# Attention, four experts and a gated layer on one core: token chunks of 384, four of them, in place of three of 512

## The chip, the core and the metric

The kernel runs on one core of one Trainium2 chip. The metric is the device time in microseconds of one execution. "PE" is the matmul engine TensorE, "PEld" its weight loads, "DVE" VectorE, "ACT" ScalarE, "POOL" GpSimd and "SP" the engine that issues most DMAs.

## What is computed

Three stages in a row, all in float32. Shapes are after the slash.

```python
# q, k, v / (2, 8, 768, 64)
k_sum = k.reshape(B, H, nb, 32, D).max(axis=3)         # 24 block keys per head
v_sum = v.reshape(B, H, nb, 32, D).mean(axis=3)
scores = concat([where(|i - j| < 16, scale * q @ k.T, -1e9), scale * q @ k_sum.T + log(32)])
x = softmax(scores) @ concat([v, v_sum])               # heads side by side: x / (1536, 512)

p = domain_probs / (domain_probs.sum(-1, keepdims=True) + 1e-9)      # / (1536, 4)
x = sum over e in 0..3 of p[:, e:e+1] * (relu(x @ w1[e]) @ w2[e])    # w1 / (512, 1024), w2 / (1024, 512)

h = x @ w_in                                           # / (512, 2048)
out = (h * sigmoid(1.702 * h)) @ w_out                 # / (2048, 512)
```

## The kernel before

**Stages.** The attention runs first, over 24 groups of four query tiles (`group`, `slot`), a software pipeline written out slot by slot. It leaves x with features on partitions, as `x_hi` and `x_lo`. Then come six parts: parts 0 to 3 are the four experts, parts 4 and 5 the two halves (1,024 hidden columns each) of the second layer. The prediction calls parts 4 and 5 the second layer.

**Three matmuls for one.** A value is split into a rounded half (`_hi`, type fp32r) and the rest (`_lo`), and `three` (lines 759 to 763) adds hi x hi, lo x hi and hi x lo into one PSUM bank. So each product costs three matmuls, each with its own load of 128 x 128 weights.

**A chunk.** A part goes over the 1,536 tokens in NCH chunks of CHUNK tokens, three of 512. `chunk` (line 800) does for each of the 8 hidden tiles f: `up(f)`, 4 x 3 matmuls that contract the 512 features into bank `h_bank(f)` with the tokens moving; then `down(f - 2)`, which adds hidden tile f - 2 into the four banks `ps_y`. In the experts' down the weights are stationary and the tokens move, for NY = 4 tiles of output features. In the second layer's down (`tokens_out`) tokens are stationary and the 512 output features move, so that the result has tokens on partitions: one `ps_y` bank for each tile of 128 tokens, four in a chunk. A call of `up` or `down` is called a block: 12 matmuls. A chunk is 16 blocks, and its first down comes after three ups.

**What the other engines do in a chunk.** In the experts ACT makes h_hi (`relu`, line 489) from the bank of up, DVE makes h_lo (`relu_low`, line 626), and down(f) waits for that (`hlo_done`). At the end of a chunk DVE multiplies the four `ps_y` banks by the expert's probabilities into `y_tmp` (`weigh`, line 646) and POOL adds them to `x_acc` (`accumulate`, line 391). In the second layer the chain is longer: ACT sigmoid (`gate`, line 495), DVE product (`gate_low`, line 634), ACT h_hi (line 498), DVE h_lo (line 637); at a chunk's end DVE copies or adds the banks into `o_acc` (lines 695 and 703), and SP stores them after the last part. The sigmoid's `sig` and `gated` share memory with `y_tmp`, so the second layer's first gate waits for accumulations. x of the second layer is split chunk by chunk (`x2_hi` on ACT, `x2_lo` on POOL).

**Weights.** SP loads a tile of weights (512 KB, up and down of one f) into one of four stages; ACT rounds it into `w_hi` (`split_hi`, line 473), POOL makes `w_lo` (`split_lo`, line 365). There is one set of weights, so the next part's tiles 0 to 4 are split during the part's last chunk, each after the tile it replaces was used, and tiles 5 to 7 once the chunk's last down is done (`y_done`). On POOL they stand behind the chunk's accumulations.

**Start of the layers.** In the last twelve attention slots PE also issues half an `up` block each (EARLY = 6 tiles of chunk 0, lines 819 to 823), so this work lies between attention matmuls.

## Time and profile before

| | us |
|---|---|
| median of two runs | 878.65 |
| lowest, highest | 876.49, 880.81 |
| span of the profiled execution, first to last instruction | 878.4 |

The page gives no time of its own for the profiled execution beside its span; the two runs are timed apart from it. The span is cut as follows: attention alone until 68.25 us, attention with early tiles until about 107.8 us, then layer chunks. Each chunk after the first lasts 43.52 us; chunk 1 starts at 135.06, part 4 (second layer) at 613.78 and the last chunk ends at 874.90.

How to read it: a matmul's record reaches from the start of its reading to a modelled end, so records of neighbours overlap; the distance between two starts is the time that one costs. In the windows view the numbers after the window are its length, the busy times of PE, PEld, DVE, ACT and POOL with their counts, the granted clock (1.00 is 2.4 GHz, 0.50 is 1.2 GHz), the DMA share and GB/s. The timeline merges neighbours of one line; "x8" is eight instructions, and the second number is from the first one's start to the last one's end.

### The profile page before, as it was taken

Reading aid. Unit: us, or ns where it says so; the run is one execution under the profiler, and the core shown is the slowest. Engines: PE = TensorE matmul, PEld = TensorE weight load, DVE = VectorE, ACT = ScalarE, POOL = GpSimd, SP = SyncE. Lnnn points to the kernel's source line nnn. Section 1 sums busy time; section 2 is a strip of 40 time slices with the busy share of each in tenths; the row PEclk is TensorE's granted clock in tenths of the full one; section 3 lists DMA queues with packets and bytes.
Section 4 is the critical chain, followed back from the end, with each engine's and each line's share of the span. In section 5 each row is a group of like instructions: output and inputs, shape, how many; then the busy total and the mean of one; then the engine's idle time right before and its main releaser. Section 6 shows DMA issues by size and latency. Waiting matters only on the chain.

```text
span 878.4 us, 11397 instructions
## 1 busy us (share of the span) xinstructions
PE 855.3 (97%) x4224; PEld 709.1 (81%) x4224; DVE 248.8 (28%) x582; ACT 222.3 (25%) x494; POOL 226.6 (26%) x155
## 2 busy tenths in 40 slices
PE   5779999999999999999999999999999999999998
PEld 4668888888888888888888888888888888888886
DVE  4875412121212121212121211112333333333333
ACT  3665611112201012201022202032512133312121
POOL 2345712034502034502034502227510023300000
PEclk9999999999999999999999999999999999999999
DMA  9996350002200002200002200003200002010101
GB/s 213 234 227 150 110 213 0 1 5 97 90 1 0 0 24 96 72 0 0 0 24 96 72 0 0 0 0 119 73 0 0 0 24 72 1 48 0 48 0 48
DMA packets 41400, 47.34 MB, mean 54 GB/s; under 512 B 14944, under 2 KB 32416, under 8 KB 41248
## 3 DMA queue, kind: packets, MB, share of 16 engines
q1 hardware_dynamic: 39168, 45.94, 18.4%
q10 hardware_dynamic: 2208, 1.08, 0.6%
q8 instruction: 14, 0.23, 0.1%
q14 instruction: 10, 0.08, 0.0%
HBM read 42.76 MB, written 3.17 MB: 52 GB/s over the span
## 4 chain that ended last, share of the span: by engine, by line
PE 94%; DMA 4%; ACT 1%; DVE 0%; SPq 0%; issue 0%; ACTq 0%; POOL 0%; DVEq 0%; POOLq 0%
PE bank L761 30%; PE bank L762 30%; PE bank L763 30%; DMA v_win<-v_win 3%; PE bank L738 2%; PE bank L753 1%; PE bank L719 1%; DMA v_raw<-v_rows 1%; PE bank L729 1%; ACT prob L442 1%; SPq L269 0%; ACTq L456 0%; POOL q_bd L344 0%; ACT v_win L452 0%; DVE k_max L563 0%
## 5 line engine op out<-in xcount | busy, mean ns | idle before, releaser
L761 PE MATMUL bank<-x_hi,w_hi 128*128 (+1 forms) x576 | 225.7, 392 | 0.0
L762 PE MATMUL bank<-x_hi,w_lo 128*128 (+1 forms) x576 | 224.4, 390 | 0.0
L763 PE MATMUL bank<-x_lo,w_hi 128*128 (+1 forms) x576 | 224.2, 389 | 0.0
L626 DVE SCALAR_TENSOR_TENSOR h_lo<-bank,h_hi 128x512 fp32r<-128x512 f32 x96 | 66.4, 691 | 356.4 <-ACT h_hi L489 356.4
L761 PE MATMUL bank<-h_hi,w_hi 128*128 128x512 f32 x384 | 149.4, 389 | 0.0
L763 PE MATMUL bank<-h_lo,w_hi 128*128 128x512 f32 x384 | 149.4, 389 | 0.0
L762 PE MATMUL bank<-h_hi,w_lo 128*128 128x512 f32 x384 | 149.4, 389 | 0.0
L365 POOL TENSOR_TENSOR w_lo<-stage,w_hi 128x1024 fp32r<-128x1024 f32 x40 | 96.8, 2437 | 162.2 <-ACT w_hi L473 162.2
L489 ACT ACTIVATE h_hi<-bank 128x512 fp32r<-128x512 f32 x96 | 56.9, 592 | 313.9 <-PE bank L763 313.9
L391 POOL TENSOR_TENSOR x_acc<-x_acc,y_tmp 128x512 f32 (+1 forms) x48 | 60.5, 1297 | 262.1 <-DVE y_tmp L646 262.1
L761 PEld LDWEIGHTS bank<-x_hi,w_hi 128*128 128x128 f32 x576 | 108.1, 188 | 23.5 <-issue 0.8
L763 PEld LDWEIGHTS bank<-x_lo,w_hi 128*128 128x128 f32 x576 | 108.3, 188 | 22.5
L762 PEld LDWEIGHTS bank<-x_hi,w_lo 128*128 128x128 f32 x576 | 108.3, 188 | 22.1
L761 PEld LDWEIGHTS bank<-h_hi,w_hi 128*128 128x128 f32 x384 | 72.1, 188 | 15.0
L763 PEld LDWEIGHTS bank<-h_lo,w_hi 128*128 128x128 f32 x384 | 72.1, 188 | 15.1
L762 PEld LDWEIGHTS bank<-h_hi,w_lo 128*128 128x128 f32 x384 | 72.0, 188 | 14.9
L761 PE MATMUL bank<-w_hi,h_hi 128*128 128x512 f32 x192 | 74.7, 389 | 0.0
L762 PE MATMUL bank<-w_hi,h_lo 128*128 128x512 f32 x192 | 74.7, 389 | 0.0
L763 PE MATMUL bank<-w_lo,h_hi 128*128 128x512 f32 x192 | 74.7, 389 | 0.0
L473 ACT ACTIVATE w_hi<-stage 128x1024 fp32r<-128x1024 f32 x40 | 41.3, 1056 | 124.8 <-PE bank L763 124.8
L634 DVE TENSOR_TENSOR y_tmp<-bank,y_tmp 128x512 f32<-128x512 f32 x48 | 33.1, 690 | 119.8 <-ACT y_tmp L495 119.8
L495 ACT ACTIVATE y_tmp<-bank 128x512 f32<-128x512 f32 x48 | 28.5, 594 | 125.3 <-PE bank L763 125.3
(48 smaller groups left out, 601.7 us busy)
## 6 DMA issues: line engine op xcount, KB each, us to landing
stage<-weights SPq DMA_DIRECT2D x48, 512.0 KB, 3.3
v_win<-v_rows SPq DMA_DIRECT2D x8, 480.0 KB, 4.8
k_raw<-k_t SPq DMA_DIRECT2D x8, 384.0 KB, 6.4
q_bd<-q_t SPq DMA_DIRECT2D x16, 192.0 KB, 6.0
v_raw<-v_rows SPq DMA_DIRECT2D x8, 384.0 KB, 7.9
p_bc<-p_rows SPq DMA_DIRECT2D x1, 3072.0 KB, 9.9
out<-p_bc SPq DMA_DIRECT2D x12, 256.0 KB, 2.0
v_win<-v_win ACTq DMA_DIRECT2D x8, 132.0 KB
```

The lines of the kernel that those rows point to most:

```text
L365: nc.gpsimd.tensor_tensor(w_lo[:, f, :], stage[:, f % NSTAGE, :], w_hi[:, f, :].bitcast(F32), ALU.subtract).then_inc(wlo_done, 1)
L391: nc.gpsimd.tensor_tensor(at, at, y_tmp[:, d, :], ALU.add).then_inc(acc_done, 1)
L442: last = nc.scalar.activation(prob[:, k % 3, t, :], masked[:, k % 2, t, :], ACT.Exp, bias=neg_max[:, k % 2, t:t + 1], scale=-1.0, accum_ou ...
L473: nc.scalar.activation(w_hi[:, f, :], stage[:, f % NSTAGE, :], ACT.Copy).then_inc(whi_done, 1)
L489: nc.scalar.activation(h_hi[:, f % NH, :], h_bank(cc, f)[:], ACT.Relu).then_inc(hhi_done, 1)
L495: nc.scalar.activation(sig[:, f % 2, :], h_bank(cc, f)[:], ACT.Sigmoid, scale=1.702).then_inc(sig_done, 1)
L626: nc.vector.scalar_tensor_tensor(h_lo[:, f % NH, :], h_bank(cc, f)[:], 0.0, h_hi[:, f % NH, :].bitcast(F32), ALU.max, ALU.subtract).then_i ...
L634: nc.vector.tensor_tensor(gated[:, f % 2, :], h_bank(cc, f)[:], sig[:, f % 2, :], ALU.mult).then_inc(gated_done, 1)
L738: last = nc.tensor.matmul(ps_v[KW:KEYS, 0:P], cst[:, at:at + NBLK], v_raw[:, u % 2, t, :], start=(t == 0), stop=(t == SEQ // P - 1))
L761: nc.tensor.matmul(dst, w_h, a_h, start=first, stop=False)
L762: nc.tensor.matmul(dst, w_l, a_h, start=False, stop=False)
L763: return nc.tensor.matmul(dst, w_h, a_l, start=False, stop=last)
```

## The change

CHUNK becomes 384 and NCH with it 4. The tiles keep their layout and PSUM its banks; matmuls, ACT, DVE and POOL instructions whose long side is the tokens use columns 0 to 383 of a bank. The second layer's down has NT = 3 token tiles in a chunk in place of four, so three `ps_y` banks and three steps of `y_done` and `y_taken`; `y_before` counts them. Its first chunk stands outside the loop, because it has to wait until all of the experts' results are taken. The unrolled chunks on ACT become loops over c in Python with one chunk more.

```diff
-CHUNK = 512
+CHUNK = 384
 NCH = TOK // CHUNK
...
+NT = CHUNK // P
...
+        def y_before(cc, tokens_out):
+
+            return NT * cc + (NY - NT) * NCH * EXPERTS if tokens_out else NY * cc
...
-            for c in range(NCH):
-                for t in range(NY):
-                    n = NY * c + t
-                    sp.wait_ge(y_taken, NY * NCH * (PARTS - 1) + n + 1)
+            for c in range(NCH):
+                for t in range(NT):
+                    n = NT * c + t
+                    sp.wait_ge(y_taken, y_before(NCH * (PARTS - 1) + c, True) + t + 1)
...
-                nc.scalar.activation(h_hi[:, f % NH, :], h_bank(cc, f)[:], ACT.Relu).then_inc(hhi_done, 1)
+                nc.scalar.activation(h_hi[:, f % NH, :], h_bank(cc, f)[:, 0:CHUNK], ACT.Relu).then_inc(hhi_done, 1)
...
             e = EXPERTS - 1
             chunk(relu, NCH * e)
-            chunk(relu, NCH * e + 1, x2_chunk=0)
-            chunk(relu, NCH * e + 2, part=e, x2_chunk=1)
+            for c in range(1, NCH - 1):
+                chunk(relu, NCH * e + c, x2_chunk=c - 1)
+            chunk(relu, NCH * e + NCH - 1, part=e, x2_chunk=NCH - 2)
             e += 1
             act.wait_ge(acc_done, NY * NCH * EXPERTS - 2)
-            chunk(gate, NCH * e, x2_chunk=2)
-            chunk(gate, NCH * e + 1)
-            chunk(gate, NCH * e + 2, part=e)
+            chunk(gate, NCH * e, x2_chunk=NCH - 1)
+            for c in range(1, NCH - 1):
+                chunk(gate, NCH * e + c)
+            chunk(gate, NCH * e + NCH - 1, part=e)
...
-                    nc.vector.tensor_tensor(y_tmp[:, d, :], ps_y[d][:], w, ALU.mult).then_inc(y_taken, 1)
+                    nc.vector.tensor_tensor(y_tmp[:, d, :], ps_y[d][:, 0:CHUNK], w, ALU.mult).then_inc(y_taken, 1)
...
-                for t in range(NY):
-                    dve.wait_ge(y_done, NY * cc + t + 1)
-                    dst = o_cols[:, bass.ds((NY * c + t) * DM, DM)]
+                for t in range(NT):
+                    dve.wait_ge(y_done, y_before(cc, True) + t + 1)
+                    dst = o_cols[:, bass.ds((NT * c + t) * DM, DM)]
...
-                    last = three(h_bank(cc, f)[:], w_hi[:, f, w], w_lo[:, f, w],
+                    last = three(h_bank(cc, f)[:, 0:CHUNK], w_hi[:, f, w], w_lo[:, f, w],
                                  x_hi[:, kt, at], x_lo[:, kt, at], kt == 0, kt == KT - 1)
...
-                for d in range(NY):
-                    if f == 0:
-                        wait_count(pe, y_taken, NY * (cc - 1) + d + 1)
+                for d in range(NT if tokens_out else NY):
+                    if f == 0 and tokens_out == 2:
+                        pe.wait_ge(y_taken, y_before(cc, False))
+                    elif f == 0:
+                        wait_count(pe, y_taken, y_before(cc - 1, tokens_out) + d + 1)
...
-                        last = three(ps_y[d][:], w_hi[:, f, w_d], w_lo[:, f, w_d],
+                        last = three(ps_y[d][:, 0:CHUNK], w_hi[:, f, w_d], w_lo[:, f, w_d],
                                      h_hi[:, f % NH, :], h_lo[:, f % NH, :], f == 0, f == FT - 1)
...
-            with pe.Fori(0, NCH) as c:
+            pe.wait_ge(x2lo_done, KT)
+            chunk(EXPERTS, 0, tokens_out=2)
+            with pe.Fori(1, NCH) as c:
                 pe.wait_ge(x2lo_done, KT * c + KT)
                 chunk(EXPERTS, c, tokens_out=True)
```

**Where instructions stand.** On PE in the chunk loop of expert 0, the end of an up block (moving `x_hi`, `x_lo`) and the start of a down block (moving `h_hi`, `h_lo`), before:

```order
540 L761 MATMUL bank2<-x_hi,w_hi 128x512
541 L762 MATMUL bank2<-x_hi,w_lo 128x512
542 L763 MATMUL bank2<-x_lo,w_hi 128x512
543 L782 REGISTER_ALU
544 L246 ISA
545 L761 MATMUL bank4<-h_hi,w_hi 128x512
546 L762 MATMUL bank4<-h_hi,w_lo 128x512
547 L763 MATMUL bank4<-h_lo,w_hi 128x512
```

And the same place now:

```order
540 L769 MATMUL bank2<-x_hi,w_hi 128x384
541 L770 MATMUL bank2<-x_hi,w_lo 128x384
542 L771 MATMUL bank2<-x_lo,w_hi 128x384
543 L790 REGISTER_ALU
544 L251 ISA
545 L769 MATMUL bank4<-h_hi,w_hi 128x384
546 L770 MATMUL bank4<-h_hi,w_lo 128x384
547 L771 MATMUL bank4<-h_lo,w_hi 128x384
```

The order is the same; both kinds of block have 384 moving columns, and the loop turns four times instead of three.

On PE at the end of a down block of the second layer, where the weights move and the tokens are stationary; banks 4 to 7 are `ps_y`, banks 0 to 3 take the ups. Before:

```order
855 L761 MATMUL bank6<-w_hi,h_hi 128x512
856 L762 MATMUL bank6<-w_hi,h_lo 128x512
857 L763 MATMUL bank6<-w_lo,h_hi 128x512
858 L761 MATMUL bank7<-w_hi,h_hi 128x512
859 L762 MATMUL bank7<-w_hi,h_lo 128x512
860 L763 MATMUL bank7<-w_lo,h_hi 128x512
861 L761 MATMUL bank2<-x_hi,w_hi 128x512
862 L762 MATMUL bank2<-x_hi,w_lo 128x512
863 L763 MATMUL bank2<-x_lo,w_hi 128x512
```

Now:

```order
843 L769 MATMUL bank5<-w_hi,h_hi 128x512
844 L770 MATMUL bank5<-w_hi,h_lo 128x512
845 L771 MATMUL bank5<-w_lo,h_hi 128x512
846 L769 MATMUL bank6<-w_hi,h_hi 128x512
847 L770 MATMUL bank6<-w_hi,h_lo 128x512
848 L771 MATMUL bank6<-w_lo,h_hi 128x512
849 L769 MATMUL bank3<-x_hi,w_hi 128x384
850 L770 MATMUL bank3<-x_hi,w_lo 128x384
851 L771 MATMUL bank3<-x_lo,w_hi 128x384
```

The down block ends with bank 6, so it has 9 matmuls in place of 12, still of 512 columns; the up behind it has 384.

On ACT at the step from the experts to the second layer (the last relu, the three late weight splits, the table load for the sigmoid, the first gates). Before:

```order
165 L489 ACTIVATE h_hi<-bank 128x512
166 L473 ACTIVATE w_hi<-stage 128x1024 x3
167 L495 ACT_TABLE_LOAD
168 L495 ACTIVATE y_tmp<-bank 128x512
169 L498 ACTIVATE h_hi<-y_tmp 128x512
```

Now:

```order
167 L494 ACTIVATE h_hi<-bank 128x384
168 L478 ACTIVATE w_hi<-stage 128x1024 x3
169 L500 ACT_TABLE_LOAD
170 L500 ACTIVATE y_tmp<-bank 128x384
171 L503 ACTIVATE h_hi<-y_tmp 128x384
```

The splits keep their 1,024 columns and their place ahead of the gate; the gate's instructions are shorter.

## Rows read from the trace of the kernel before

**Rows 1.** The page's head and its first part, busy times.
```profile
span 878.4 us, 11397 instructions
PE 855.3 (97%) x4224; PEld 709.1 (81%) x4224; DVE 248.8 (28%) x582; ACT 222.3 (25%) x494; POOL 226.6 (26%) x155
```

**Rows 2.** The page's fourth part, the chain that ended last.
```profile
PE 94%; DMA 4%; ACT 1%; DVE 0%; SPq 0%; issue 0%; ACTq 0%; POOL 0%; DVEq 0%; POOLq 0%
PE bank L761 30%; PE bank L762 30%; PE bank L763 30%; DMA v_win<-v_win 3%; PE bank L738 2%; PE bank L753 1%; PE bank L719 1%; DMA v_raw<-v_rows 1%; PE bank L729 1%; ACT prob L442 1%; SPq L269 0%; ACTq L456 0%; POOL q_bd L344 0%; ACT v_win L452 0%; DVE k_max L563 0%
```

**Rows 3.** The page's fifth part: matmul groups; columns: busy us, mean ns of one.
```profile
L761 PE MATMUL bank<-x_hi,w_hi 128*128 (+1 forms) x576 | 225.7, 392 | 0.0
L761 PE MATMUL bank<-h_hi,w_hi 128*128 128x512 f32 x384 | 149.4, 389 | 0.0
L761 PE MATMUL bank<-w_hi,h_hi 128*128 128x512 f32 x192 | 74.7, 389 | 0.0
```

**Rows 4.** Windows: us; PE, PEld, DVE, ACT, POOL busy; clock. Last: sum of 68.25 to 106.34.
```profile
135.06:178.58 43.52, 43.52 (x194) 36.04 (x192) 8.04 (x13) 4.78 (x8) 4.90 (x5) 1.00 0.00 0
613.78:657.30 43.52, 43.52 (x194) 36.04 (x193) 15.28 (x21) 15.95 (x24) 17.32 (x11) 1.00 0.11 37
831.38:874.90 43.52, 43.52 (x193) 35.85 (x191) 13.80 (x21) 9.85 (x16) 0.00 (x0) 1.00 0.06 24
...
sum 38.09, PE 38.09 PEld 31.72 DVE 20.92 ACT 26.58 POOL 22.52; mean PE 3.46 PEld 2.88 DVE 1.90 ACT 2.42 POOL 2.05
```

**Rows 5.** Timeline of PE and PEld inside a chunk; columns: start, us.
```profile
200.34 0.39 PE L761 MATMUL bank<-x_hi,w_hi 128*128 x1
200.56 0.39 PE L762 MATMUL bank<-x_hi,w_lo 128*128 x1
...
200.34 0.19 PEld L762 LDWEIGHTS bank<-x_hi,w_lo 128*128 128x128 f32 x1
200.57 0.19 PEld L763 LDWEIGHTS bank<-x_lo,w_hi 128*128 128x128 f32 x1
```

**Rows 6.** Timeline of PE and PEld, plain f32 matmuls of one attention slot.
```profile
70.24 0.27 PE L719 MATMUL bank<-k_win,q_bd 128*128 128x120 f32 x1
...
70.24 1.05 PE L719 MATMUL bank<-k_win,q_bd 128*128 128x120 f32 x8
71.13 0.60 PE L729 MATMUL bank<-cst,prob 128*120 128x128 f32 x4
...
70.25 0.86 PEld L719 LDWEIGHTS bank<-k_win,q_bd 128*128 128x128 f32 x7
```

**Rows 7.** Timeline of ACT, DVE and POOL where the second layer begins.
```profile
613.98 2.96 ACT L473 ACTIVATE w_hi<-stage 128x1024 fp32r<-128x1024 f32 x3 [6.62 <-PE bank L763]
616.95 1.28 ACT L495 ACT_TABLE_LOAD   x1
618.25 0.60 ACT L495 ACTIVATE y_tmp<-bank 128x512 f32<-128x512 f32 x1
619.60 0.63 ACT L498 ACTIVATE h_hi<-y_tmp 128x512 fp32r<-128x512 f32 x1 [0.76 <-DVE y_tmp L634]
...
620.27 0.72 DVE L637 TENSOR_TENSOR h_lo<-y_tmp,h_hi 128x512 fp32r<-128x512 f32 x1 [0.70 <-ACT h_hi L498]
622.29 1.51 DVE L637 TENSOR_TENSOR h_lo<-y_tmp,h_hi 128x512 fp32r<-128x512 f32 x1 [0.70 <-ACT h_hi L498]
...
613.03 5.05 POOL L391 TENSOR_TENSOR x_acc<-x_acc,y_tmp 128x512 f32<-128x512 f32 x4 [3.67 <-DVE y_tmp L646]
618.03 8.02 POOL L365 TENSOR_TENSOR w_lo<-stage,w_hi 128x1024 fp32r<-128x1024 f32 x3
```

**Rows 8.** Groups of ACT and DVE by line and form; columns: busy us, mean ns.
```profile
L489 ACT ACTIVATE h_hi<-bank 128x512 fp32r<-128x512 f32 x96 | 56.9, 592 | 313.9 <-PE bank L763 313.9
L473 ACT ACTIVATE w_hi<-stage 128x1024 fp32r<-128x1024 f32 x40 | 41.3, 1056 | 124.8 <-PE bank L763 124.8
...
L607 DVE TENSOR_TENSOR x_lo<-bank,x_hi 128x256 fp32r<-128x256 f32 x24 | 9.9, 413 | 2.3 <-ACT x_hi L468 2.2
```

More of the change, by code:

```diff
@@ L332, in _ @@
             for c in range(NCH):
-                for t in range(NY):
-                    n = NY * c + t
-                    sp.wait_ge(y_taken, NY * NCH * (PARTS - 1) + n + 1)
+                for t in range(NT):
+                    n = NT * c + t
+                    sp.wait_ge(y_taken, y_before(NCH * (PARTS - 1) + c, True) + t + 1)
                     sp.dma_start(out[n * P:(n + 1) * P, :], o_acc[:, n, :]).then_inc(out_done, 16)
-            sp.wait_ge(out_done, 16 * NY * NCH)
+            sp.wait_ge(out_done, 16 * NT * NCH)
         @block.gpsimd
@@ L494, in gate @@
                 act.wait_ge(h_done, FT * cc + f + 1)
-                nc.scalar.activation(sig[:, f % 2, :], h_bank(cc, f)[:], ACT.Sigmoid, scale=1.702
+                nc.scalar.activation(sig[:, f % 2, :], h_bank(cc, f)[:, 0:CHUNK], ACT.Sigmoid, scale=1.702
                                      ).then_inc(sig_done, 1)
@@ L517, in chunk @@
                 if part is not None:
-                    act.wait_ge(y_done, NY * (cc + 1))
+                    act.wait_ge(y_done, y_before(cc + 1, isinstance(cc, int) and cc >= NCH * EXPERTS))
                     for f in range(FT - 3, FT):
@@ L537, in _ @@
                 relu(0, f)
-            chunk(relu, 1)
-            chunk(relu, 2, part=0)
+            for c in range(1, NCH - 1):
+                chunk(relu, c)
+            chunk(relu, NCH - 1, part=0)
             with act.Fori(1, EXPERTS - 1) as e:
@@ L545, in _ @@
             chunk(relu, NCH * e)
-            chunk(relu, NCH * e + 1, x2_chunk=0)
-            chunk(relu, NCH * e + 2, part=e, x2_chunk=1)
+            for c in range(1, NCH - 1):
+                chunk(relu, NCH * e + c, x2_chunk=c - 1)
+            chunk(relu, NCH * e + NCH - 1, part=e, x2_chunk=NCH - 2)
             e += 1
             act.wait_ge(acc_done, NY * NCH * EXPERTS - 2)
-            chunk(gate, NCH * e, x2_chunk=2)
-            chunk(gate, NCH * e + 1)
-            chunk(gate, NCH * e + 2, part=e)
+            chunk(gate, NCH * e, x2_chunk=NCH - 1)
+            for c in range(1, NCH - 1):
+                chunk(gate, NCH * e + c)
+            chunk(gate, NCH * e + NCH - 1, part=e)
             with act.Fori(NCH * (PARTS - 1), NCH * PARTS) as cc:
@@ L625, in relu_low @@
                 dve.wait_ge(hhi_done, FT * cc + f + 1)
-                nc.vector.scalar_tensor_tensor(h_lo[:, f % NH, :], h_bank(cc, f)[:], 0.0,
+                nc.vector.scalar_tensor_tensor(h_lo[:, f % NH, :], h_bank(cc, f)[:, 0:CHUNK], 0.0,
                                                h_hi[:, f % NH, :].bitcast(F32), ALU.max, ALU.subtract
@@ L633, in gate_low @@
                 dve.wait_ge(sig_done, n + 1)
-                nc.vector.tensor_tensor(gated[:, f % 2, :], h_bank(cc, f)[:], sig[:, f % 2, :], ALU.mult
+                nc.vector.tensor_tensor(gated[:, f % 2, :], h_bank(cc, f)[:, 0:CHUNK], sig[:, f % 2, :], ALU.mult
                                         ).then_inc(gated_done, 1)
@@ L699, in _ @@
                     gate_low(cc, f)
-                for t in range(NY):
-                    dve.wait_ge(y_done, NY * cc + t + 1)
-                    dst = o_cols[:, bass.ds((NY * c + t) * DM, DM)]
+                for t in range(NT):
+                    dve.wait_ge(y_done, y_before(cc, True) + t + 1)
+                    dst = o_cols[:, bass.ds((NT * c + t) * DM, DM)]
                     nc.vector.tensor_tensor(dst, ps_y[t][:], dst, ALU.add).then_inc(y_taken, 1)
@@ L819, in _ @@
                 if slot >= EARLY_SLOT:
-                    pe.wait_ge(xlo_done, GROUPS * (KT - 1) + CHUNK // (GT * QT))
+                    pe.wait_ge(xlo_done, GROUPS * (KT - 1) + -(-CHUNK // (GT * QT)))
                     f, half = divmod(slot - EARLY_SLOT, 2)
```

## Prediction

> **What bounds the kernel now.** I read the page from the top. The busy line has PE at 97% of the span and every other compute engine below 30% [rows 1]; the chain that ended last is 94% PE, and its three big entries are the lines 761 to 763, where the helper `three` issues its matmuls [rows 2]. So the question is what one of these matmuls costs and how many there are. The groups give the number per line: 576 in up, 384 in the experts' down, 192 in the second layer's down [rows 3]. Times three lines that is 1,728 + 1,152 + 576 = 3,456, each with 512 moving columns and a weight load of its own.
>
> The busy column can't price them: the mean of one is 389 ns, and 3,456 of those are more than the whole span, because the records overlap. The price is the distance from start to start. A chunk has 8 x (12 + 12) = 192 matmuls, and whole chunks last 43.52 us in both layers, with PE busy throughout and the clock at 1.00, the upper of its levels, 2.4 GHz [rows 4]. That is 226.67 ns each, as the starts 0.22 to 0.23 us apart in the timeline say [rows 5]. All waits of PE inside the chunks are hidden. Streaming 512 columns at 2.4 GHz takes 213.33 ns, so 13.33 ns of each step is something else. What that something is decides this case, since the change leaves the streamed columns alone and makes more, shorter matmuls.
>
> **The change, part by part.**
>
> *Count.* Up and the experts' down move token columns, so their matmuls get 384 columns and become 4/3 as many: (1,728 + 1,152) x 4/3 = 3,840. The second layer's down has tokens as the stationary side and 512 model columns moving: 3 token tiles in each of four chunks, 12 as before, so its 576 matmuls stay as they are. 960 more matmuls, 960 more weight loads, the same columns.
>
> *The price of a 384-column matmul* is in no row. From below: 160 ns of streaming plus the smallest surplus that any row shows. A plain f32 matmul of 128 columns follows its neighbour by (0.60 - 0.27) / 3 = 0.11 us [rows 6], which is two cycles a column (106.7 ns) and 2 to 3 ns more; that gives 162.5. From above: 226.67, the 512-column step itself. Between these lie two readings of the 13.33 ns. If they belong to the instruction, the step is 160 + 13.33 = 173.33. If they belong to the columns (544 cycles for 512, one in sixteen lost, for instance because four-byte operands are fed at the full rate, which the plain f32 rows don't ask for), it is 170.0. I take 173.33, because each step has exactly one change of weights to which a loss of 32 cycles could belong, while a loss by columns needs a feed that is a little too slow. The rows don't tell the two apart, as every matmul of this type has the same length.
>
> The weight load is not in the way. A load's record is 0.19 us long [rows 5], longer than 160 ns, but in the attention slots seven loads of 128 columns lie in 0.86 us: (0.86 - 0.19) / 6 = 0.112 us apart, with matmuls between them (1.05 - 0.27) / 7 = 0.111 us apart [rows 6]. Loads overlap in their records; one per 0.112 us can be had, and the new step asks for one per 0.173.
>
> Sum: 3,840 x 173.33 = 665.6 us and 576 x 226.67 = 130.6 us, together 796.2. Before: 3,456 x 226.67 = 783.4. Cost 12.8 us; by the bounds -28.8 (at 162.5) to +217.6 (at 226.67, 960 more of them).
>
> *A page's rule on this price.* The row says 226.67 ns for 512 columns [rows 4]. The Trainium skill, "TensorE: Matmul & The Clock Gate", section "Back-to-back issue gap", gives columns / 2.4 + 2.5 ns for an isolated one: 215.8 for 512, which the trace contradicts by 11 ns. An estimate by that page for 384 is 162.5, and with the rest of the sum as it stands 849.9 + 1.5 = 851.4 us.
>
> *Chunk boundaries.* A block of twelve up matmuls shrinks from 2.72 to 2.08 us, and PE reaches the first down of a chunk three blocks after the chunk starts: 8.16 us before, 6.24 now. What that down needs (ACT's h_hi, DVE's h_lo of tile 0) does not all shrink. Two kinds of boundary matter.
> Between experts ACT first splits the last three weight tiles, 2.96 us together [rows 7], which the change doesn't touch, then makes one relu tile of 0.48 us (0.592 for 512, 1.056 for 1,024 [rows 8], so 0.91 ns a column), and DVE follows with 0.55 (0.413 for 256 [rows 8] and 0.69 to 0.72 for 512 [rows 7]). With handovers that is done some 4.3 us after the chunk starts: hidden, 1.9 us to spare.
> Into the second layer there is more [rows 7]. The chunk starts at 613.78. ACT splits until 616.95, loads its table until 618.25, makes the sigmoid, DVE the product, ACT h_hi (from 619.60), DVE h_lo (620.27 + 0.72 = 620.99). That is 7.21 us in, and PE wants it at 8.16: 0.95 us of cover. Now: 3.13 us until the splits are done, 1.28 table, 0.48, 0.55, 0.51 and the handovers bring h_lo to its start at 6.1 us and, 0.6 long, to its end at 6.7. PE wants it at 6.24, so at least 0.45 us is exposed. It can be more: the same instruction took 1.51 us at 622.29 while POOL was in its run of three w_lo tiles, 8.02 us from 618.03. POOL gets to that run after four accumulations (5.05 us before [rows 7], three quarters of it now, 3.8), so it is in the middle of it at 6.1. I take 1.4 us in all, once. Behind the waiting down stand the rest of the chunk and everything after it on PE, so it is paid in full.
> At the boundary into the kernel's last part the same sum without table load and accumulations ends near 5.4 us, or 6.2 with a collision: about the 6.24 at hand. I put 0.1 us on it. Terms from both: 0 to 3 us, taken 1.5.
>
> *The early tiles.* Twelve half tiles of chunk 0 stand between attention instructions. In the stretch that holds eleven of them PE is busy all 38.09 us, while ACT is at 26.58 and DVE at 20.92 [rows 4]. Each of them now has 6 x 128 fewer columns, 0.32 us less; 3.8 us of streaming moves behind the attention. PE has the work either way, so it costs nothing as long as PE stays the bound in those slots. ACT at 70% is the next one there. If its chain took over in every slot, the 3.8 us would be lost. I take 0, nearest to the row.
>
> *Other engines.* ACT, DVE and POOL make 4/3 as many, shorter instructions with one fixed part each. They have 43.52 us for 15.28 to 17.32 us of work in the heaviest window [rows 4]; hidden. POOL's x_lo of one chunk more stands ahead of the weight tiles, but the tiles are due only at the next chunk. Register work and branches of one loop turn more lie in PE's lead. SP's stores keep size and number, and the end of the kernel after the last matmul is the same.
>
> Sum: 12.8 + 1.5 = 14.3 us. The profiled span is 878.4 us against a median of 878.65, so nothing lies between the two worth a term. Forecast 878.65 + 14.3 = 893 us.
>
> **The rivals.**
> *The loss goes with the columns.* 3,840 x 170.0 + 130.6 = 783.4, the same as before; there remain the 1.5 us at the boundaries: 880.2 us. For it: 43.52 us is 17/16 of the streaming time to the last digit, and the plain f32 rows, at half the feeding rate, have almost no surplus [rows 6]. Against it: the change of weights once per step would have to cost nothing.
> *The weight load becomes the bound.* If this type's matmul waited for the recorded end of its load, each step would be at least 0.19 us, since the load starts with the matmul before it [rows 5]. It decides from the point where streaming is shorter than 0.19 us: 384 columns are, 512 are not. 3,840 x 0.19 = 729.6, plus 130.6, less 783.4, plus 1.5: 957 us, slower by 9%. Against it: the loads 0.112 us apart [rows 6], though those are plain f32. The Trainium skill, "Perfetto Trace Analysis", section "Identifying the Most-Contended Engine", tells the reader to judge TensorE's headroom by the share of LDWEIGHTS records and not of matmuls. That share is 81% now [rows 1] and would be near 100% with 960 more, which by that rule speaks against the change; the overlapping load records speak against the rule.
> *Only the full 512 columns lose.* If shorter matmuls have the small surplus of the plain f32 rows, the step is 162.5 and the time 851.4 us, faster by 3%.
> *More waits than counted.* The instruction cost as forecast, and in addition most of the early slots' 3.8 us or a second collision of DVE with POOL: 896.5 to 900 us.
>
> **How the numbers follow.** Fixed loss 0.50, loss by columns 0.31, more waits 0.08, weight load 0.06, only full width 0.05. The range is 878 to 898: it holds the first two and part of the fourth, and leaves out the weight load, the full-width case and the worst of the waits. A change of 2% (17.6 us; about what a measurement of this kernel tells from none) is at 861 and 896. Faster: 0.05. Slower: 0.06 from the weight load, 0.05 from more waits and 0.03 from the forecast's own upper end, 0.14. Same: 0.81.
>
> **What would show it.** In the profile of the changed kernel: an expert's chunk window of 192 matmuls lasting 33.28 us (173.33 ns each) if the loss is fixed, 32.64 if it goes with the columns, 31.2 if only full width loses, 36.5 if the load is the bound. In the second layer 96 x 173.33 + 72 x 226.67 = 32.96 us. One idle stretch on PE of 0.5 to 2.5 us, 6.2 us into the first chunk of the second layer, with h_lo as releaser; none between experts. The slots of the early tiles PE-bound as now, each about 0.3 us shorter. I am wrong if an expert chunk is outside 32 to 34 us, or if PE waits in every chunk.

## The result and the profile after

The changed kernel took 897.22 us (two runs, 897.19 and 897.24) against 878.65 before (876.49 to 880.81): 1.0201 times as long, 95% interval 1.0166 to 1.0236. The forecast was 893 us, in a range of 878 to 898.

The head of the page after, its busy line and the first line of the chain that ended last answer to [rows 1] and [rows 2]:

```profile
span 895.2 us, 13843 instructions
PE 872.8 (97%) x5184; PEld 836.2 (93%) x5184; DVE 264.3 (30%) x662; ACT 234.2 (26%) x562; POOL 228.6 (26%) x175
...
PE 93%; DMA 3%; ACT 1%; DVE 1%; issue 1%; SPq 0%; ACTq 0%; POOL 0%; DVEq 0%; POOLq 0%
```

PE's matmuls went from 4,224 to 5,184: 960 more, as counted. Its share stayed at 97%, so the time is in the matmuls and not in new idleness. The groups of matmuls of line 769, which is the first of the three of `three` now (columns: busy us, mean ns of one, idle before them), answer to [rows 3]:

```profile
L769 PE MATMUL bank<-x_hi,w_hi 128*128 (+1 forms) x768 | 258.3, 336 | 0.0
L769 PE MATMUL bank<-h_hi,w_hi 128*128 128x384 f32 x512 | 171.0, 334 | 0.0
L769 PE MATMUL bank<-w_hi,h_hi 128*128 128x512 f32 x192 | 75.0, 391 | 2.5 <-DVE h_lo L645 2.5
```

768 and 512 in place of 576 and 384, the 192 of the second layer's down unchanged, and a releaser where there was none: DVE's h_lo. The windows of one chunk of the experts, the first of the second layer and one of the last part (us; PE, PEld, DVE, ACT, POOL busy; clock) answer to the single rows of [rows 4]:

```profile
155.76:189.04 33.28, 33.28 (x193) 33.28 (x193) 6.45 (x13) 3.94 (x8) 3.93 (x5) 1.00 0.00 0
...
621.68:657.52 35.84, 33.56 (x169) 30.23 (x169) 13.74 (x20) 13.81 (x24) 14.82 (x11) 1.00 0.18 59
...
791.68:825.04 33.36, 33.36 (x170) 30.30 (x169) 10.98 (x20) 8.13 (x16) 0.00 (x0) 1.00 0.06 24
```

An expert chunk is 192 x 173.33 ns to the last digit. The second layer, forecast at 32.96, has 33.36 where PE never waits, and its first chunk 35.84 with PE busy for 33.56 of it.

**Where the 16.8 us between the spans went.** Between the end of chunk 0 and the last matmul lie 17 chunks before, 17 x 43.52 = 739.84 us, and in the changed kernel 15 of the experts and 8 of the second layer, from 122.48 to 891.76: 769.28 us. That is 15 x 33.28 + 8 x 32.96 = 762.88, and two surpluses of 3.2 us. One is waiting: 2.55 at 627.8, 0.19 at 755.3, 0.49 at 763.9 (each is what the step into the wait and the slower first step behind it last beyond the usual ones). The other is 0.40 in each of the eight second-layer chunks. Ahead of that, chunk 0 ends 12.58 us earlier. Of this, 10.24 (43.52 - 33.28) is chunk 0 being smaller; 1.75 is the first early matmul, which starts at 66.50 instead of 68.25; the remaining 0.6 is that the first three early matmuls of before (starts 590, 427 and 286 ns apart) came while the granted clock was at 0.50, 1.2 GHz, and those of the changed kernel at 1.00. The spans' difference is then:

| term | us |
|---|---|
| 960 more steps of 13.33 ns (23.04 - 10.24) | +12.8 |
| changes of width in the second layer, 8 x 0.40 | +3.2 |
| waits for h_lo | +3.2 |
| start of the early matmuls | -1.75 |
| clock of the first three of them | -0.6 |
| sum; spans 895.2 - 878.4 = 16.8 | +16.85 |

The last two terms are not the change's: that start lies behind the attention's waits for data and moves from execution to execution (66.03, 66.86 and 67.64 us in experiments 4 to 6, which leave this stage as it is). The change's own terms come to 19.2 us, and the medians of the times differ by 18.6 in the result and by 19.1 in experiment 4. The stretch of eleven early slots, busy throughout before [rows 4], is still busy: 34.01 of 34.03 us (66.50 to 100.53) against 38.09, with ACT at 26.54.

**The width changes.** The timeline of PE (start, us, operation) between an up block and a down block in the second layer:

```profile
651.19 0.33 PE L771 MATMUL bank<-x_lo,w_hi 128*128 128x384 f32 x1
651.36 0.39 PE L769 MATMUL bank<-w_hi,h_hi 128*128 128x512 f32 x1
651.59 0.40 PE L770 MATMUL bank<-w_hi,h_lo 128*128 128x512 f32 x1
651.82 0.40 PE L771 MATMUL bank<-w_lo,h_hi 128*128 128x512 f32 x1
652.06 0.39 PE L769 MATMUL bank<-w_hi,h_hi 128*128 128x512 f32 x1
...
653.44 0.39 PE L769 MATMUL bank<-w_hi,h_hi 128*128 128x512 f32 x1
```

From 651.36 to 653.44 are nine steps in 2.08 us; nine of 226.67 would be 2.04. The nine are 224 to 236 ns long in turn, and after them the surplus stays at 0.04 us. Back at 384 columns the first dozen steps lie between 171 and 185 ns and are 0.026 us late in all. There and back is 0.067 us. A chunk's blocks run up three times, down once, up once and so on to three downs at the end, which makes six such pairs: 0.40 us.

**The wait.** ACT, DVE, POOL and PE where the second layer begins, to be read against [rows 7]:

```profile
621.88 2.96 ACT L478 ACTIVATE w_hi<-stage 128x1024 fp32r<-128x1024 f32 x3 [4.80 <-PE bank L771]
624.86 1.28 ACT L500 ACT_TABLE_LOAD   x1
627.27 0.53 ACT L503 ACTIVATE h_hi<-y_tmp 128x384 fp32r<-128x384 f32 x1 [0.62 <-DVE y_tmp L642]
...
627.83 2.48 DVE L645 TENSOR_TENSOR h_lo<-y_tmp,h_hi 128x384 fp32r<-128x384 f32 x1 [0.59 <-ACT h_hi L503]
...
621.28 3.94 POOL L396 TENSOR_TENSOR x_acc<-x_acc,y_tmp 128x384 f32<-128x384 f32 x4 [0.49 <-DVE y_tmp L654]
625.19 7.38 POOL L370 TENSOR_TENSOR w_lo<-stage,w_hi 128x1024 fp32r<-128x1024 f32 x3
...
630.36 0.50 PE L769 MATMUL bank<-w_hi,h_hi 128*128 128x512 f32 x1 [2.28 <-DVE h_lo L645]
```

h_lo starts at 627.83, 6.15 us into the chunk, and lies inside POOL's run of w_lo. It takes 2.48 us; the same instruction takes 0.56 at 634.05, where POOL is idle. Single instructions of POOL, taken from narrower windows, show what sets the length. The first is at this wait, the next two pairs at the waits of 0.19 and 0.49 us, and the last is the one beside before's h_lo of 1.51 us [rows 7]:

```profile
627.55 2.34 POOL L370 TENSOR_TENSOR w_lo<-stage,w_hi 128x1024 fp32r<-128x1024 f32 x1
...
752.78 2.40 POOL L370 TENSOR_TENSOR w_lo<-stage,w_hi 128x1024 fp32r<-128x1024 f32 x1 [1.79 <-ACT w_hi L478]
754.26 1.33 DVE L645 TENSOR_TENSOR h_lo<-y_tmp,h_hi 128x384 fp32r<-128x384 f32 x1 [0.59 <-ACT h_hi L503]
...
761.53 2.41 POOL L370 TENSOR_TENSOR w_lo<-stage,w_hi 128x1024 fp32r<-128x1024 f32 x1
762.55 1.80 DVE L645 TENSOR_TENSOR h_lo<-y_tmp,h_hi 128x384 fp32r<-128x384 f32 x1 [0.59 <-ACT h_hi L503]
...
620.39 2.86 POOL L365 TENSOR_TENSOR w_lo<-stage,w_hi 128x1024 fp32r<-128x1024 f32 x1
```

Each of these three h_lo ends 0.42 us after the POOL instruction that was running when it started (627.55 + 2.34 = 629.89, and h_lo ends at 630.31), and before's, with 512 columns, 0.55 us after it. So a collision costs what is left of POOL's one instruction, and its price depends on the moment: 2.06 us were left at 627.83, 0.96 at before's 622.29, and only 0.17 at before's first h_lo (620.27, 0.72 us long), which therefore cost PE nothing.

### The profile page after: what moved, and what is told of

Read it like the earlier page. It is cut to its first block, busy times and chain, and to the rows that moved or that the text cites. A ratio compares the mean times of both kernels' runs of the same rounds, so it can differ in the third digit from the quotient of the medians.

```text
span 895.2 us, 13843 instructions
## 1 busy us (share of the span) xinstructions
PE 872.8 (97%) x5184; PEld 836.2 (93%) x5184; DVE 264.3 (30%) x662; ACT 234.2 (26%) x562; POOL 228.6 (26%) x175
## 4 chain that ended last, share of the span: by engine, by line
PE 93%; DMA 3%; ACT 1%; DVE 1%; issue 1%; SPq 0%; ACTq 0%; POOL 0%; DVEq 0%; POOLq 0%
PE bank L769 30%; PE bank L771 29%; PE bank L770 29%; DMA v_win<-v_win 2%; PE bank L746 2%; PE bank L727 1%; PE bank L761 1%; DMA v_raw<-v_rows 1%; PE bank L737 1%; ACT prob L447 1%; DVE h_lo L645 0%; ACT w_hi L478 0%; SPq L274 0%; POOL q_bd L349 0%; ACTq L461 0%
## 5 line engine op out<-in xcount | busy, mean ns | idle before, releaser
L634 DVE SCALAR_TENSOR_TENSOR h_lo<-bank,h_hi 128x384 fp32r<-128x384 f32 x128 | 71.3, 557 | 362.3 <-ACT h_hi L494 362.3
L769 PE MATMUL bank<-h_hi,w_hi 128*128 128x384 f32 x512 | 171.0, 334 | 0.0
L770 PE MATMUL bank<-h_hi,w_lo 128*128 128x384 f32 x512 | 171.0, 334 | 0.0
L771 PE MATMUL bank<-h_lo,w_hi 128*128 128x384 f32 x512 | 171.0, 334 | 0.0
L494 ACT ACTIVATE h_hi<-bank 128x384 fp32r<-128x384 f32 x128 | 62.4, 488 | 351.2 <-PE bank L771 351.1
L769 PEld LDWEIGHTS bank<-x_hi,w_hi 128*128 128x128 f32 x768 | 144.1, 188 | 3.3 <-issue 0.6
L770 PEld LDWEIGHTS bank<-x_hi,w_lo 128*128 128x128 f32 x768 | 144.2, 188 | 2.0
L771 PEld LDWEIGHTS bank<-x_lo,w_hi 128*128 128x128 f32 x768 | 144.1, 188 | 0.0
L396 POOL TENSOR_TENSOR x_acc<-x_acc,y_tmp 128x384 f32 (+1 forms) x64 | 62.9, 1014 | 289.5 <-DVE y_tmp L654 289.5
L642 DVE TENSOR_TENSOR y_tmp<-bank,y_tmp 128x384 f32<-128x384 f32 x64 | 35.6, 557 | 115.6 <-ACT y_tmp L500 115.6
```

What stands on the lines that cost most here:

```text
L396: nc.gpsimd.tensor_tensor(at, at, y_tmp[:, d, :], ALU.add).then_inc(acc_done, 1)
L494: nc.scalar.activation(h_hi[:, f % NH, :], h_bank(cc, f)[:, 0:CHUNK], ACT.Relu).then_inc(hhi_done, 1)
L634: nc.vector.scalar_tensor_tensor(h_lo[:, f % NH, :], h_bank(cc, f)[:, 0:CHUNK], 0.0, h_hi[:, f % NH, :].bitcast(F32), ALU.max, ALU.subtrac ...
L642: nc.vector.tensor_tensor(gated[:, f % 2, :], h_bank(cc, f)[:, 0:CHUNK], sig[:, f % 2, :], ALU.mult).then_inc(gated_done, 1)
L769: nc.tensor.matmul(dst, w_h, a_h, start=first, stop=False)
L770: nc.tensor.matmul(dst, w_l, a_h, start=False, stop=False)
```

## The experiments

**1. A matmul by itself.** A kernel that leaves out the whole computation: 72 matmuls in a row of each kind, each with its own weight load, in the layers' type (fp32r), then in bfloat16. `run(n, cols)` issues n matmuls with that many moving columns, and `wcols` is the number of weight columns, 128 where it isn't given.

```diff
+ for cols in (512, 448, 384, 320, 256, 192, 160, 128):
+     run(72, cols)
+ for wcols in (64, 32):
+     for cols in (512, 384, 256):
+         run(72, cols, wcols=wcols)
+ for cols in (512, 384, 256, 128):
+     run(72, cols, a=xb, s=wb)
```

> Leaves the whole computation out: 72 matmuls in a row of each kind and nothing beside them, so only the distances between starts in the trace count. Fixed loss (32 cycles a matmul): fp32r steps of 226.7, 200.0, 173.3, 146.7, 120.0 ns for 512, 448, 384, 320, 256 columns, and a floor near 112 ns (the weight load) for 192, 160 and 128. Loss by columns (one sixteenth): 226.7, 198.3, 170.0, 141.7, 113.3. With 64 and 32 weight columns in place of 128: if the loss belongs to the loading of the weights it shrinks with them (to some 220 ns for 512 with 64 and 216 with 32); if it belongs to the matmul or its type it stays at 226.7. The last four rows are bfloat16 with 128 weight columns: 215.8 for 512 if the type makes the loss, 226.7 if the change of weights does.

The timeline of PE, grouped (start, us of the group, form, count). A step is (us of the group - one record) / (count - 1); a record of 384 columns is 0.33 us, so (8.48 - 0.33) / 47 = 0.1734:

```profile
26.83 11.51 PE L63 MATMUL bank<-x,w 128*128 128x448 f32 x56
41.76 8.48 PE L63 MATMUL bank<-x,w 128*128 128x384 f32 x48
53.82 7.35 PE L63 MATMUL bank<-x,w 128*128 128x320 f32 x49
64.74 5.44 PE L63 MATMUL bank<-x,w 128*128 128x256 f32 x44
72.80 5.41 PE L63 MATMUL bank<-x,w 128*128 128x192 f32 x47
...
126.74 4.47 PE L63 MATMUL bank<-x,w 128*64 128x256 f32 x38
...
172.78 11.39 PE L63 MATMUL bank<-xb,wb 128*128 128x512 bf16 x52
187.79 8.45 PE L63 MATMUL bank<-xb,wb 128*128 128x384 bf16 x51
```

| columns | 512 | 448 | 384 | 320 | 256 | 192, 160, 128 |
|---|---|---|---|---|---|---|
| fp32r step, ns | 226.7 | 202.7 | 173.3 | 146.7 | 120.0 | 111.6 |
| less streaming at 2.4 GHz | 13.3 | 16.0 | 13.3 | 13.3 | 13.3 | (floor) |
| bfloat16 step, ns | 215.8 | | 162.5 | | 109.2 | 55.8 at 128 |

The loss is a fixed one, with 448 columns an exception for which no run shows a reason. Below 256 the step stops at 111.6 ns, whatever the columns: that is the distance between loads in [rows 6], so the weight load is probably the bound there, though no run shortened the load at these widths. The idea that the loss belongs to the loading, and shrinks with a shorter load, didn't hold: with 64 and 32 weight columns 384 stays at 173.3 and 512 even grows to 230.2 and 231.7; only 256 falls, to 113.3 and 117.8. The type decides it: bfloat16 loses 2.5 ns at each width. The Trainium skill, "TensorE: Matmul & The Clock Gate", section "Back-to-back issue gap", has columns / 2.4 + 2.5 ns for an isolated matmul; the bfloat16 row agrees at four widths, the fp32r row at none.

**2. Changes of width by themselves.** The same kernel, widths taking turns, no other engine at work.

```diff
+ for _ in range(6):
+     run(12, 384)
+     run(9, 512)
...
+ for _ in range(36):
+     run(1, 384)
+     run(1, 512)
...
+ for _ in range(6):
+     run(12, 384, a=xb, s=wb)
+     run(12, 512, a=xb, s=wb)
```

> Leaves the whole computation out: runs of fp32r matmuls whose width changes. In the second layer of the changed kernel a down block of 9 x 512 columns after 384-column matmuls takes 40 ns more than 9 x 226.7, and the 384-column ones after it 26 ns more. Theory A, the change of width costs it: the same 40 and 26 ns appear here with nothing else on the chip at work; alternating matmul by matmul costs some 33 ns a matmul or more; from 448 to 512 it costs less, from 256 to 512 more. Theory B, another engine's traffic or the waits cost it: here all runs keep 173.3 and 226.7 ns from the first matmul on.

Window of one run of nine with 512 columns after twelve with 384 (columns as above):

```profile
39.53:41.61 2.08, 2.08 (x10) 1.69 (x10) 0.00 (x0) 0.00 (x0) 0.00 (x0) 1.00 0.00 0
```

It takes 2.08 us with every other engine idle, the same series of 224 to 236 ns as in the kernel; twelve of 384 after 512 take 2.106 (2.08 + 0.026). So the 0.40 us a chunk is TensorE's own and no fight over SBUF. The idea that each first matmul after a change pays some 33 ns fell: alternating one by one costs 7 ns a pair (175 + 232). From 384 to 512 it is a settling over about nine matmuls. 256 to 512 costs 27 ns over five and back gains 8; 448 to 512 costs 14 over three. In bfloat16 (1.950 and 2.590 us per twelve) there is none.

**3. The kernel before with more matmuls and the same chunks.** Each matmul of the layers as two of 256 columns; DVE, ACT, POOL and the chunks stay.

```diff
-                nc.tensor.matmul(dst, w_h, a_h, start=first, stop=False)
-                nc.tensor.matmul(dst, w_l, a_h, start=False, stop=False)
-                return nc.tensor.matmul(dst, w_h, a_l, start=False, stop=last)
+                for n, at in enumerate((slice(0, 256), slice(256, 512))):
+                    nc.tensor.matmul(dst[:, at], w_h, a_h[:, at], start=first and n == 0, stop=False)
+                    nc.tensor.matmul(dst[:, at], w_l, a_h[:, at], start=False, stop=False)
+                    mm = nc.tensor.matmul(dst[:, at], w_h, a_l[:, at], start=False, stop=last and n == 1)
+                return mm
```

> The kernel before, chunks of 512, but each matmul of the layers is issued as two of 256 columns into the two halves of its bank. Nothing else moves: chunks, waits and the work of the other engines stay. Fixed loss: 6,912 matmuls of 120.0 ns = 829.4 us against 783.4, so 46 us more, some 924 us, and whole chunks of 46.08 us. Loss by columns: 113.3 ns each, chunks of 43.52 us and the time of before. Weight load as bound at its record's 0.19 us: 1,313 us in the layers, over 1,400 in all; at 112 ns a load it stays hidden under either theory.

923.99 us against 881.09 for before on the same chip, 1.0494 (1.0462 to 1.0526). The window of a chunk:

```profile
180.39:226.47 46.08, 46.08 (x387) 46.08 (x386) 8.20 (x13) 9.50 (x13) 17.13 (x10) 1.00 0.17 57
```

384 steps of 120.0 ns are 46.08 us. The fixed loss alone gives 18 x 2.56 = 46.1 us, 3.2 more than the 42.9 measured. The two profiled spans differ by 43.8: 43.5 in the 17 chunks after the first, 1.6 in chunk 0 and 1.05 in a wait, less 2.4 for early matmuls that start at 65.87 instead of 68.25. The wait is at the second layer's first down, though its cover grew: h_lo met nearly a whole instruction of POOL and took 2.97 us. So chunks of 512 are not free of this collision; in before's profiled execution only the last 0.17 us of an instruction were left, and whether that is so in others no run shows. PEld is busy for all of the window and is not the bound, since 120.0 lies above the floor of 111.6 and is the streaming plus the same 13.3.

**4. The changed kernel again**, no edit, more runs of it.

> The changed kernel once more, beside the three variants of it. All theories: 895 to 898 us, the same stalls of PE (2.5 us at the first down of the second layer, 0.5 at the first down of the last part) and second-layer chunks of 33.36 us.

897.83 us (896.61 to 900.72, six runs) against 878.77 (875.31 to 882.59, eleven), 1.0221 (1.0193 to 1.0248). PE around the same wait, then a window behind it:

```profile
629.91 0.50 PE L769 MATMUL bank<-w_hi,h_hi 128*128 128x512 f32 x1 [2.27 <-DVE h_lo L645]
632.23 0.63 PE L771 MATMUL bank<-w_lo,h_hi 128*128 128x512 f32 x1
...
631.40:634.80 3.40, 3.40 (x11) 3.10 (x10) 2.14 (x3) 0.52 (x1) 0.70 (x1) 0.50 0.70 241
```

The wait of 2.55 us came back to the hundredth. In this execution the granted clock fell to 0.50 behind it, from 631.4 to 634.8, and the chunk took 37.44 us instead of 35.84: a wait can cost more than its own length. The profile of the first run shows no such fall, so it is no part of the 16.8.

**5. POOL held back where DVE's h_lo is due.** The last three w_lo of part 4, and of part 5, wait until the new part's first h_lo is done.

```diff
                 for d in range(NY):
                     accumulate(NCH * (e + 1) - 1, NCH - 1, d)
+                if isinstance(e, int):
+                    pool.wait_ge(hlo_done, FT * NCH * EXPERTS + 1)
                 for f in range(FT - 3, FT):
                     split_lo(e + 1, f)
...
             for f in range(FT):
+                if f == FT - 3:
+                    pool.wait_ge(hlo_done, FT * NCH * (PARTS - 1) + 1)
                 split_lo(PARTS - 1, f)
```

> The changed kernel with one thing moved: POOL begins the last three w_lo tiles of part 4, and of part 5, only when DVE's first h_lo of the new part is done, so the two can't meet. Collision theory: h_lo takes 0.56 us in place of 2.48, PE's stall at the first down of the second layer falls from 2.55 to 0.6 us and the one at the first down of the last part from 0.49 to 0.1 or none, 2.3 us less in all (894.9 against 897.2). Theory that ACT's splits and table load are all of it: the stalls stay, as h_lo's input is late anyway, and the time with them.

DVE, POOL and PE at the same place:

```profile
629.09 0.56 DVE L649 TENSOR_TENSOR h_lo<-y_tmp,h_hi 128x384 fp32r<-128x384 f32 x1 [0.59 <-ACT h_hi L507]
...
629.72 5.07 POOL L370 TENSOR_TENSOR w_lo<-stage,w_hi 128x1024 fp32r<-128x1024 f32 x2 [3.25 <-DVE h_lo L649]
...
629.70 0.50 PE L773 MATMUL bank<-w_hi,h_hi 128*128 128x512 f32 x1 [0.35 <-DVE h_lo L649]
```

h_lo is back at 0.56 us, and PE stands 0.63 us instead of 2.55; the first chunk of the second layer is 33.95 us, and the 0.49 at the last part is gone (33.36). So 1.9 of the 2.55 us are the collision with POOL, and 0.6 is that the chain of splits, table load, sigmoid, product, h_hi and h_lo is longer than three up blocks. In the trace 2.4 us are won; the wait of 0.19 us, at the end of part 4, is outside this edit and stays. The median, 896.21 us (892.19 to 898.93, six runs), is 1.6 below that of experiment 4, less than the runs differ among themselves; the times alone wouldn't show it.

**6. Fewer width changes.** In the last part alone, up and down blocks in pairs: three runs of up and three of down in place of six each.

```diff
+PAIRED = [("up", 0), ("up", 1), ("up", 2), ("up", 3), ("down", 0), ("down", 1), ("up", 4), ("up", 5),
+          ("down", 2), ("down", 3), ("up", 6), ("up", 7), ("down", 4), ("down", 5), ("down", 6), ("down", 7)]
...
-                chunk(PARTS - 1, c, tokens_out=True)
+                cc = NCH * (PARTS - 1) + c
+                for kind, f in PAIRED:
+                    if kind == "up":
+                        up(PARTS - 1, cc, c, f)
+                    else:
+                        down(cc, f, True)
```

> The changed kernel with the last part's blocks in pairs (four ups, two downs, two ups, two downs, two ups, four downs), so a chunk changes width three times each way in place of six. Theory that the change of width costs (67 ns there and back): chunks of the last part 33.16 us against 33.36, 0.8 us in four chunks. Theory that each 384-to-512 block costs by its length: 33.36 as before.

A chunk of the last part:

```profile
792.41:825.57 33.16, 33.16 (x169) 30.23 (x168) 10.98 (x20) 8.14 (x16) 0.00 (x0) 1.00 0.06 24
```

This is 33.16 against 33.36: half of the changes, half of the 0.40. The first chunk of the part is at 33.16 too, so the wait of 0.49 us is gone; here the first down comes after four ups. The whole takes 897.74 us (two runs); 0.8 us can't be seen in it, and the window is the evidence.

**7. Chunks of 256, six of them.**

```diff
-CHUNK = 384
+CHUNK = 256
```

> The changed kernel with CHUNK = 256, six chunks. Fixed loss: 120.0 ns a matmul, expert chunks of 23.04 us, 5,760 x 120.0 + 576 x 226.7 = 821.8 us, 25.6 more than with 384. PE reaches a part's first down 4.3 us after the chunk starts, before ACT has split, so there is a wait at every part boundary, some 0.5 us between experts and 4 at the second layer; changes of width (9 chunks of 6 down blocks of 6 matmuls) more too. In all 925 to 935 us. Loss by columns: 113.3 ns and chunks of 21.76 us, 890 to 900 us.

932.97 us (930.35 and 935.6), 1.0618 (1.057 to 1.0667). An expert chunk, one of the second layer, and PE at its first down:

```profile
182.50:205.54 23.04, 23.04 (x194) 23.04 (x193) 4.81 (x13) 3.07 (x8) 2.82 (x5) 1.00 0.00 0
694.64:717.16 22.52, 22.52 (x145) 20.51 (x144) 8.18 (x19) 6.42 (x16) 0.00 (x0) 1.00 0.00 0
...
652.30 0.50 PE L769 MATMUL bank<-w_hi,h_hi 128*128 128x512 f32 x1 [3.52 <-DVE h_lo L645]
653.57 0.63 PE L770 MATMUL bank<-w_hi,h_lo 128*128 128x512 f32 x1
```

192 x 120.0 = 23.04: the loss holds once more. The rest of the cost is waits that grow as chunks shrink: 3.8 us at the second layer, 1.4 at the end of part 4, 2.3 at the last part, 1.0 in the last expert chunk, with the clock at 0.50 behind the two longest (the record of 0.63 us). The waits expected between experts did not come: the fixed work there still fits into three blocks. And the width changes cost 0.12 us a chunk (22.52 less 22.40, which is six times the 27 - 8 ns of experiment 2), not 0.40 or more; their price depends on the pair of widths.

**8. The kernel before with bfloat16 halves.** The split x = hi + lo keeps some 16 bits of each value instead of nearly all, so this one computes less exactly.

```diff
-F32R = mybir.dt.float32r
+F32R = mybir.dt.bfloat16
...
-                nc.gpsimd.tensor_tensor(w_lo[:, f, :], stage[:, f % NSTAGE, :], w_hi[:, f, :].bitcast(F32),
+                nc.gpsimd.tensor_tensor(w_lo[:, f, :], stage[:, f % NSTAGE, :], w_hi[:, f, :],
...
```

> The kernel before with its split halves (w, x and h, hi and lo) in bfloat16 in place of fp32r; the same three matmuls, the same chunks of 512. It carries about 16 bits of each value, fewer than before. Theory that the type makes the loss: a step of 215.8 ns in place of 226.7, chunks of 41.44 us, 3,456 x 215.83 = 745.9 against 783.4 us, some 841 us. Theory that in this kernel something else holds the step (the traffic, the banks, the waits): chunks stay above 43 us and the time near 878.

840.73 us (839.53 to 841.16, four runs) against 879.55, 0.9563 (0.9534 to 0.9592). A window as long as the distance from chunk to chunk (starts at 169.70 and 211.14), and the group of the loads of line 762 (busy us, mean ns of one, idle):

```profile
171.86:213.30 41.44, 41.28 (x190) 18.76 (x192) 8.04 (x12) 11.45 (x16) 15.68 (x10) 1.00 0.20 63
...
L762 PEld LDWEIGHTS bank<-x_hi,w_lo 128*128 128x128 bf16 x576 | 56.3, 98 | 66.6
```

192 x 215.83 = 41.44. Some records of matmuls are missing from this trace (4,147 of 4,224), which is why PE shows 41.28. The load's record is 98 ns in place of 188, and the surplus 2.5 in place of 13.3.

**9. The changed kernel with bfloat16 halves**, the same edit.

> The changed kernel with the same change of type. Type theory: 162.5 ns a step and no cost for a change of width, expert chunks of 31.2 us, second-layer chunks of 96 x 162.5 + 72 x 215.8 = 31.14 us, 748.3 us of matmuls, only 2.4 more than with chunks of 512. PE comes to the second layer's first down at 5.85 us, so its stalls are longer, 3 to 4.5 us together. In all 845 to 849 us, 0.5 to 1% above the bfloat16 kernel with chunks of 512, where fp32r has 2.1%. Theory that the cost of the change is in its boundaries and not in the matmuls: the distance between the two stays near 18 us.

845.09 us (842.82 to 849.82, four runs), 0.9615 of before (0.9566 to 0.9664). A chunk of the experts:

```profile
152.58:183.78 31.20, 31.20 (x194) 18.76 (x192) 6.41 (x13) 3.92 (x8) 3.87 (x5) 1.00 0.00 0
```

192 x 162.5 = 31.20; second-layer chunks are 31.14 us, without a cost for width. The change of chunks costs 4.4 us here instead of 18.6: 960 x 2.5 ns = 2.4, and the waits (2.3 us in the first chunk of the second layer, 0.3 in that of the last part, against 1.4 in the same chunk of experiment 8). These make some 3.7 of the 4.4, and the rest is less than the runs differ among themselves. That is the change with its main term taken away, and what is left is about what the terms left over would give. Both kernels with this type are faster than both without it.

## Why the prediction was right, and where it was off

**Count.** Right: 960 more matmuls, 960 more loads, the second layer's down unchanged.

**The price of a 384-column matmul.** Right to the nanosecond: 173.33, in 15 expert chunks of the kernel and by itself in experiment 1, and 120.0 at 256 columns in experiments 1, 3 and 7. The term of 12.8 us is measured as 12.8. The reason given for it, that the 32 cycles belong to the change of weights, is only half borne out: it goes with the instruction, but a load of a quarter of the columns leaves it as it is, and bfloat16, with as many changes of weights, has 2.5 ns. What it is in fp32r stays open, so the choice of 173.33 over 170.0 was right without its reason being shown.

**The rivals.** Loss by columns (170.0, a chunk of 32.64) and loss at full width alone (162.5, 31.20) fall with the window of 33.28; the second of these is what bfloat16 does, at every width. The weight load as bound (0.19 us a step, 36.5 us a chunk) falls with it too: PEld's share rose from 81 to 93%, towards the near 100% that this rival named, and the step stayed where the streaming puts it. Experiment 3 has PEld at 100% of a chunk with the same 13.3 ns; the load becomes the bound at 111.6 ns, which is its pitch of [rows 6] and not its record of 188. By the rule of the Trainium skill, "Perfetto Trace Analysis", section "Identifying the Most-Contended Engine", the load's share was to show the headroom; here the trace disagrees, because the load records overlap. More waits than counted was the rival whose time, 896.5 to 900 us, the measured one falls into. It is borne out in part: there were more waits than counted, but of its two places the early slots lost nothing, and the second collision of DVE with POOL cost 0.49 us. The rest of the distance is a term that no rival names, the changes of width.

**Chunk boundaries.** Right place, releaser and time: the long stall is at the first down of the second layer, for an h_lo that starts 6.15 us in, and there is none between experts. The size was too small. The step that failed is "I take 1.4 us in all, once", and the 1.5 for both boundaries: measured 2.55, 0.19 and 0.49, together 3.2. The forecast's 0.45 us without a collision is 0.6 in experiment 5. The collision was priced by an h_lo of 1.51 us [rows 7], as if its length were fixed. It isn't: h_lo ends 0.42 us (at 384 columns) after POOL's running instruction, so the price is what is left of that instruction, here 2.06 us, and h_lo took 2.48, 1.9 more than alone. By the same sum a whole w_lo of 2.4 us would have made it 2.8, an estimate. Nor was it once: the h_lo behind the other two waits took 1.33 and 1.80 us, where the forecast had nothing and 0.1 us. The upper end of the term, 3 us, was about right.

**The second layer's chunk.** "96 x 173.33 + 72 x 226.67 = 32.96" is the other step that failed, by a term put at nothing. The kernel before has one width in all its layers, so no row showed a change of width. It costs 0.067 us there and back, 48 times: 3.2 us (experiments 2 and 6).

**The early tiles.** Right at zero: the slots are shorter by what their columns give (4.06 us over eleven of them, 3.5 for the columns and the rest for the clock of the first), and PE is busy throughout.

**The base.** The forecast started from the median, 878.65, taking the profiled span of 878.4 as the same thing. In every run since then the time is 1.8 to 2.0 us above the span (897.19 and 895.2 in the changed kernel's), so before's profiled execution was some 1.6 to 1.8 us above its median.

Measured less forecast, 897.22 - 892.95 = 4.27 us: 3.2 of width, 1.7 of waits, 1.8 of base, less 2.35 of an earlier and better clocked start, makes 4.35. The last two belong together and say nothing of the change: before's profiled execution started its layers late, and so was above its median. Without them the change costs 19.2 us where 14.3 were forecast, and the sum would be 897.9. The measured time lies inside the range by 0.8 us, less than single runs differ (experiment 4 has one at 900.72), so that it lies inside is in part luck. The direction and three quarters of the size are not: the one big term was right, and its price was measured by itself.

## What to carry to other kernels

Price a matmul by its step from start to start in the type in use, as columns at the granted clock plus a constant, and read the constant from a window that PE fills: a change of tile width then costs or gives the constant times the difference in count. A narrower tile shortens the cover of everything that doesn't shrink with it (weight splits, table load, another engine's long instructions), so look for the chain with the least to spare and for what a moved instruction will lie beside: a DVE operation with two SBUF inputs beside POOL is priced by the time that POOL's instruction still has to run. If the constant is large, ask about the type before the tile: here bfloat16 halves are worth 4.4%, at a cost in exactness, while of the chunk widths tried (512, 384 and 256) 512 is the fastest.

## What the runs showed of the hardware that was not expected

- fp32r matmuls with 128 weight columns have 13.33 ns over the streaming at 512, 384, 320 and 256 columns, 16 at 448, and a floor of 111.6 ns; bfloat16 has 2.5. Why, no run here shows.
- A change of width in fp32r is paid over the next matmuls, three to nine of them (40 ns for 384 to 512, 26 for 512 to 384, 27 for 256 to 512, -8 back) and not at all in bfloat16 (384 and 512).
- A DVE operation with two SBUF inputs went from 0.56 to 2.48 us beside a POOL operation between other SBUF tiles, and PE waited for its result. Whenever h_lo of the second layer started while a w_lo ran, it ended 0.41 to 0.42 us after that instruction with 384 columns (the changed kernel, experiments 4 to 6), 0.55 to 0.56 with 512 (before) and 0.28 with 256 (experiment 7). DVE's product, with one input in a PSUM bank, kept its 0.54 to 0.56 us beside the same instructions.
- Behind a wait of 2.3 to 3.8 us PE's granted clock sometimes fell to 1.2 GHz for some 3.4 us (experiment 4, twice in experiment 7), and sometimes, behind the same wait of 2.55 us, did not (the changed kernel's first profile, experiment 6). What decides it stays open.
